# Attention: score passes over 64 rows a head, and another order of the passes within a chunk

### Which function is being tuned?

```python
batch, n_heads, seq, head_dim = (4, 8, 768, 48)
# attention, for each head:
for t in range(S):
    kt, vt, rt = (k[:, :, t], v[:, :, t], r[:, :, t])
    cur = np.einsum('bhd,bhe->bhde', u[None] * kt, vt)
    y[:, :, t] = np.einsum('bhd,bhde->bhe', rt, state + cur)
    state = w[None, :, :, None] * state + np.einsum('bhd,bhe->bhde', kt, vt)
# experts: x is y as (3072, 384)
skip_score = x @ w_skip
do_compute = skip_score > 0
...
logits = xc @ w_gate
e_idx = np.argmax(logits, axis=1)
...
out[do_compute] = xc + y
# last layer: h = x @ w_in; g = h * tanh(softplus(h)); g @ w_out
```

### What does the change do?

The score passes address rows 0 to 63 and 64 to 127 instead of 48 rows of each half; the rows added hold zeros. TensorE issues a chunk's passes in this order: half of the next chunk's scores, the state's addition, the gate of two chunks ago, transposes, output from the state, the even heads' output from the chunk, the other half of the next scores, the odd heads' output. Before it was: scores, the state's addition, transposes, output from the state, output from the chunk, gate of the chunk before. VectorE sums the state ahead of the decays, and masks last in each turn of its loop. The logits lie one slot further on in their PSUM bank.

```diff
--- before.py
+++ after.py
@@ -391,22 +391,22 @@
                     else:
                         with dve.If(b > 0):
                             result(b - 1, NC - 1)
+                    if c + 1 < NC:
+                        summed(b, c)
                     if c + 2 < NC:
                         decayed(b, c + 2)
+                    else:
+                        with dve.If(b < B - 1):
+                            decayed(b + 1, c + 2 - NC)
                     if c + 1 < NC:
-                        if c + 2 == NC:
-                            with dve.If(b < B - 1):
-                                decayed(b + 1, 0)
-                        masked(b, c + 1)
-                        summed(b, c)
                         decayed_rows(b, c + 1)
                         bonuses(b, c + 1)
+                        masked(b, c + 1)
                     else:
                         with dve.If(b < B - 1):
-                            decayed(b + 1, 1)
-                            masked(b + 1, 0)
                             decayed_rows(b + 1, 0)
                             bonuses(b + 1, 0)
+                            masked(b + 1, 0)
             result(B - 1, NC - 1)
 
         @block.scalar
@@ -470,15 +470,16 @@
             for s in x_stored:
                 pe.sem_inc(s, 16)
 
-            def scores(b, c):
+            def scores(b, c, qs):
                 i = b * NC + c
-                pe.wait_ge(dec_ready, done(i))
-                for g in range(2):
-                    pe.wait_ge(att_ready[g], done(i - 2))
-                for q in range(PAIRS):
+                if 0 in qs:
+                    pe.wait_ge(dec_ready, done(i))
+                    for g in range(2):
+                        pe.wait_ge(att_ready[g], done(i - 2))
+                for q in qs:
                     cols = slice(q * P, (q + 1) * P)
                     for g in range(2):
-                        rows = slice(g * SLOT, g * SLOT + D)
+                        rows = slice(g * SLOT, (g + 1) * SLOT)
                         mm = nc.tensor.matmul(ps_att[c % 2][g][:, cols], kT[rows, c % 2, cols], rT[rows, c % 3, cols],
                                               start=True, stop=True)
                         if q == PAIRS - 1:
@@ -504,12 +505,13 @@
                                           start=(q == 0), stop=False, skip_group_check=True)
                 mm.then_inc(state_read, 1)
 
-            def from_chunk(b, c):
+            def from_chunk(b, c, gs):
                 n = c % RING
                 i = b * NC + c
-                pe.wait_ge(rows_loaded[n], load_done(b, c))
-                pe.wait_ge(x_ready, done(i - 1))
-                for g in range(2):
+                if 0 in gs:
+                    pe.wait_ge(rows_loaded[n], load_done(b, c))
+                    pe.wait_ge(x_ready, done(i - 1))
+                for g in gs:
                     pe.wait_ge(att_ready[g], done(i))
                     for q in range(PAIRS):
                         h = 2 * q + g
@@ -517,7 +519,8 @@
                         mm = nc.tensor.matmul(ps_y[:, cols], att[:, c % 2, g, q * P:(q + 1) * P], rows_in[:, n, 2, cols],
                                               start=(c == 0 and g == 0 and q == 0), stop=(g == 1 and q == PAIRS - 1),
                                               skip_group_check=True)
-                mm.then_inc(y_done, 1)
+                if 1 in gs:
+                    mm.then_inc(y_done, 1)
 
             def turn_x(b, c):
                 i = b * NC + c
@@ -531,11 +534,18 @@
                 i = b * NC + c
                 pe.wait_ge(xT_ready, done(i))
                 for j in range(KT):
-                    mm = nc.tensor.matmul(ps_gate[:, bass.ds((i + 1) * G, G)], xT[:, c % 2, j * P:(j + 1) * P],
+                    mm = nc.tensor.matmul(ps_gate[:, bass.ds((i + 2) * G, G)], xT[:, c % 2, j * P:(j + 1) * P],
                                           gate_w[:, j, :], start=(j == 0), stop=(j == KT - 1))
                 mm.then_inc(gated, 1)
 
-            scores(0, 0)
+            def early(b, c):
+                scores(b, c, (0, 1))
+
+            def late(b, c):
+                scores(b, c, (2, 3))
+
+            early(0, 0)
+            late(0, 0)
             pe.wait_ge(pool_consts, 5)
             pe.wait_ge(k_grown, POW - 1)
             for q in range(PAIRS):
@@ -546,23 +556,30 @@
             with pe.Fori(0, B) as b:
                 for c in range(NC):
                     if c + 1 < NC:
-                        scores(b, c + 1)
+                        early(b, c + 1)
                         chunk_kv(b, c)
                     else:
                         with pe.If(b < B - 1):
-                            scores(b + 1, 0)
+                            early(b + 1, 0)
+                    if c > 1:
+                        gate(b, c - 2)
+                    else:
+                        with pe.If(b > 0):
+                            gate(b - 1, NC + c - 2)
                     if c > 0:
                         turn_x(b, c - 1)
                         from_state(b, c)
                     else:
                         with pe.If(b > 0):
                             turn_x(b - 1, NC - 1)
-                    from_chunk(b, c)
-                    if c > 0:
-                        gate(b, c - 1)
+                    from_chunk(b, c, (0,))
+                    if c + 1 < NC:
+                        late(b, c + 1)
                     else:
-                        with pe.If(b > 0):
-                            gate(b - 1, NC - 1)
+                        with pe.If(b < B - 1):
+                            late(b + 1, 0)
+                    from_chunk(b, c, (1,))
+            gate(B - 1, NC - 2)
             turn_x(B - 1, NC - 1)
             gate(B - 1, NC - 1)
         attention.close()
@@ -926,7 +943,7 @@
                     mm.then_inc(redo_turned, 1)
                     pe.wait_ge(redo_xT_ready, i + 1)
                     for j in range(KT):
-                        mm = nc.tensor.matmul(ps_gate[:, bass.ds((i + 1) * G, G)], redo_xT[:, j * P:(j + 1) * P],
+                        mm = nc.tensor.matmul(ps_gate[:, bass.ds((i + 2) * G, G)], redo_xT[:, j * P:(j + 1) * P],
                                               gate_w[:, j, :], start=(j == 0), stop=(j == KT - 1))
                     mm.then_inc(redo_gated, 1)
 
...
```

More of the change, by code:

```diff
@@ L1014, in _ @@
                 dve.wait_ge(redo_gated, NT)
-            logits = ps_gate[:, G:(NT + 1) * G].rearrange("p (i g) -> p i g", g=G)
+            logits = ps_gate[:, 2 * G:(NT + 2) * G].rearrange("p (i g) -> p i g", g=G)
             step(nc.vector.tensor_reduce(top[:], logits[:, :, 0:E], AX.X, ALU.max))
```

### What did one profiled run look like?

The page is one execution under the profiler, slowest core; times in us unless marked ns, Lnnn a source line. Parts: engine busy times, 40 slices in busy tenths (PEclk is TensorE's granted clock), DMA queues, the critical chain, the costliest instruction groups (busy, mean ns, idle before and its releaser), DMA issues.

```text
span 869.4 us, 12638 instructions
## 1 busy us (share of the span) xinstructions
PE 791.0 (91%) x4462; PEld 736.1 (85%) x4462; DVE 522.2 (60%) x589; ACT 424.0 (49%) x586; POOL 144.9 (17%) x155
## 2 busy tenths in 40 slices
PE   4899999999924999999398999999999999999997
PEld 3898999989913999999377889888898889888986
DVE  6544434454383767676326865776577666775676
ACT  2233223223302564455146757756666567656771
POOL 3444444454311122212100000000000000000000
PEclk9855655555656999999698999999999999999999
DMA  5445454445105666666310101100000010000101
GB/s 189 146 155 209 145 191 157 157 161 178 64 20 204 208 216 228 214 222 208 109 36 0 37 1 37 37 0 36 2 34 11 25 36 0 36 0 1 38 0 37
DMA packets 36826, 82.26 MB, mean 95 GB/s; under 512 B 4042, under 2 KB 22620, under 8 KB 36802
## 3 DMA queue, kind: packets, MB, share of 16 engines
q1 hardware_dynamic: 30096, 70.79, 23.9%
q0 software_dynamic: 2304, 6.23, 2.0%
q10 hardware_dynamic: 4402, 4.93, 1.6%
HBM read 70.21 MB, written 12.58 MB: 95 GB/s over the span
## 4 chain that ended last, share of the span: by engine, by line
PE 44%; DVE 4%; ACT 2%; issue 1%; ACTq 0%; DVEq 0%
PE ps_h L1319 7%; PE ps_h L1320 7%; PE ps_h L1321 7%; PE ps_res L1335 7%; PE ps_res L1336 7%; PE ps_res L1337 7%; PE ps_h L1310 1%; ACT h L1393 1%; DVE n L1447 1%; DVE n L1445 1%; DVE g_lo L1451 1%; ACT e L1397 0%; DVE g_hi L1449 0%; DVE e L1458 0%; DVE n L1462 0%
## 5 line engine op out<-in xcount | busy, mean ns | idle before, releaser
L1335 PE MATMUL ps_res<-both_hi,g_hi 128*128 128x384 f32 x352 | 120.8, 343 | 4.2 <-DVE g_lo L1437 4.2
L1393 ACT ACTIVATE h<-ps_h 128x512 f32<-128x512 f32 x96 | 56.7, 598 | 130.7 <-PE ps_h L1321 109.2
L1336 PE MATMUL ps_res<-both_lo,g_hi 128*128 128x384 f32 x352 | 120.3, 342 | 0.0
L1337 PE MATMUL ps_res<-both_hi,g_lo 128*128 128x384 f32 x352 | 120.1, 341 | 0.0
L1319 PE MATMUL ps_h<-x_hi,both_hi 128*128 128x512 f32 x288 | 115.0, 399 | 1.9 <-DVE x_lo L1423 1.4
L1320 PE MATMUL ps_h<-x_lo,both_hi 128*128 128x512 f32 x288 | 114.7, 398 | 0.0
L1321 PE MATMUL ps_h<-x_hi,both_lo 128*128 128x512 f32 x288 | 114.7, 398 | 0.0
L443 ACT ACTIVATE v_bonus<-rows_in,bonus 128x48 f32<-128x48 f32 x192 | 45.9, 321 | 136.5 <-DVE x_out L361 108.7
L1462 DVE SCALAR_TENSOR_TENSOR n<-e 128x2048 f32<-128x2048 f32 x24 | 55.0, 2292 | 45.6 <-ACT e L1397 45.6
L1458 DVE TENSOR_SCALAR e<-h 128x2048 f32<-128x2048 f32 x24 | 29.5, 1227 | 86.6 <-ACT h L1393 86.6
L318 DVE TENSOR_TENSOR rT<-turned_in,r_pow 128x512 f32<-128x512 f32 x24 | 17.4, 724 | 104.6 <-DMA turned_in<-in_turned_rk 103.0
(11 more groups left out here) (173 smaller groups left out, 1674.9 us busy)
## 6 DMA issues: line engine op xcount, KB each, us to landing
w_in<-in_moe_w SPq DMA_DIRECT2D x18, 1536.0 KB, 6.8
rows_in<-in_rows_rkv SPq DMA_DIRECT2D x24, 576.0 KB, 5.2
turned_in<-in_turned_rk SPq DMA_DIRECT2D x24, 512.0 KB, 4.0
w_stage<-in_w_pieces SPq DMA_DIRECT2D x24, 256.0 KB, 2.7
x_rows<-x_out ACTq DMA_DIRECT2D x24, 192.0 KB, 1.9
x<-x_rows SPq DMA_DIRECT2D x6, 768.0 KB, 4.6
out_rows<-res SPq DMA_DIRECT2D x24, 192.0 KB, 1.9
x_tok<-x_rows,rows_from POOLq DMA_INDIRECT x20, 4.8
```

Source lines behind the costliest of these rows:

```text
L1335: nc.tensor.matmul(dst, g_hi[:, q % 2, f, toks], wout_hi[:, at, :], start=lead, stop=False)
L1336: nc.tensor.matmul(dst, g_hi[:, q % 2, f, toks], wout_lo[:, at, :], start=False, stop=False)
L1337: mm = nc.tensor.matmul(dst, g_lo[:, q % 2, f, toks], wout_hi[:, at, :], start=False, stop=end)
L1393: nc.scalar.activation(h2[:, q % 2, f, :], ps_h2[f][:], ACT.Copy).then_inc(h2_ready[f], 1)
```

### How long did it take before?

| | |
|---|---|
| median of three runs | 874.46 us (868.15 to 875.83) |
| the profiled execution, time | 871.2 us |
| its span | 869.4 us |
| TensorE busy (matmul) | 791.0 us, 91% |
| VectorE, ScalarE, GpSimd busy | 522.2, 424.0, 144.9 us |
| mean granted TensorE clock | 0.864 |

### Faster or slower?

Slower: a run takes 3.1% more time than it did.

The changed kernel took 901.21 us (median of five runs, 891.37 to 901.76) against 871.46 us before (868.15 to 875.83): ratio 1.031, 95% interval 1.027 to 1.035. It is slower. The profiled execution took 891.37 us, its span is 889.6 us, and the mean granted clock over that span reads 0.840 (before: 0.864). It is the shortest of the five and 10 us under their median, so its trace shows 20 us of the 30 us of loss.

The account below looks back on a forecast made before the run. The prediction took TensorE at about half clock, and a second loop through VectorE, GpSimd and loads, to bound attention's 24 chunks. Savings of 22 to 43 us, taken as 36, gave 874 - 36 = 838 us, 8 in 10 between 812 and 870.

Parts of the forecast that it names:

- TensorE busy nearly throughout at about half clock: In attention TensorE is busy 58.94 of 60 us at clock 0.54; the 24 chunks take about 215 us, 9.0 each.
- A second loop through VectorE's late state sum, GpSimd and the loads: In attention, VectorE, GpSimd and SyncE's loads wait in turn, 9.9 us, holding a chunk near 9.5 us at high clock.
- 14.4 us over two chunks: That attention loop with the state sum ahead of decays and masks, ScalarE's 4.0 us included: 7.2 us a chunk.
- The high clock most of the time: In attention, spreading score passes and putting 9-column gate passes beside full ones was expected to keep TensorE's clock mostly high.
- 7.2 to 8.1 us a chunk: Attention chunk time after the change: 7.2 us at best, 8.1 with a quarter of chunks still near 10.7.
- 64 rows cost no columns: In attention's score passes, addressing 64 rows instead of 48 adds no columns on TensorE.
- Nothing is added to TensorE: In attention, the change was claimed to add no work to TensorE.
- The two-chunk wait of the gate is off the path: In attention, running the gate two chunks late was claimed to be off the path.
- The sum, 36 us saved of 24 chunks: Attention saving taken between 22 and 43 us: 874 - 36 = 838 us for the kernel.
- two sums of 22 and 43 us: Attention savings over 24 chunks: 43 us at 7.2 us a chunk, 22 us at 8.1, both from 9.0.
- The strongest way to the other side: In attention, mixed order denies TensorE the clock-raising dense stretch: 10.7 us a chunk, kernel 915 us; slower by over 1%: 0.12.

### Why was the prediction wrong?

It forecast 838 us within 812 to 870; the kernel took 901 us. The main cause of the outcome is the new place of the gate's 9-column passes, between the state's addition and the transposes. With them there TensorE of the changed kernel was held at a granted clock of 0.50 for the last 216 us of attention. That the place matters is shown in both directions. The kernel before with this move alone took 890.5 us, ratio 1.020 (1.013 to 1.028), at a granted clock of 0.50 for 60.00 busy us of 60. The changed kernel with those passes moved to the end of the chunk, and nothing else altered, took 843.1 us, ratio 0.969 (0.960 to 0.977). From 29 us to the end of attention its mean clock was 0.73, against 0.54 in the changed kernel and 0.59 before.

How the place does it is read from the traces: the passes break up a dense stretch (state addition, transposes, output from the state), and in the kernel before all nine rises from the low to the high clock fall within or just behind transposes and output from the state, eight of them with the state addition ahead. That it is the thinness of the gate's passes that counts was not tested with other passes. The place is also not the whole rule. The changed kernel with whole score and output passes, gate still in the middle, took 849 to 856 us in three of eleven runs and 874 to 886 us in the rest; the changed kernel itself never took less than 891 us in five. So the halves have a part in the loss where the gate is in the middle. With the gate at the end they do no such harm: both kernels with halves and the gate there took 843 and 853 us.

Point by point:

- **TensorE busy nearly throughout at about half clock.** Right in the main: 58.94 of 60 us at 0.54. The sum takes 10.7 us for a chunk at the low clock; no run shows that term itself. The trace of before has 10.80 us, those with the halves 11.3 us low and 6.1 to 6.4 us high. Two readings were off. The window of 24 to 36 us that it read as all high was low up to 28.8 us. The 24 chunks took 223.6 us (15.7 to 239.3 us), 9.3 us each, not 215 us and 9.0.
- **A second loop through VectorE's late state sum, GpSimd and the loads holds a chunk near 9.5 us even at the high clock.** Borne out in part. The terms it added give 9.9 us, more than the 9.3 us that a chunk took before, and in 36 to 216 us TensorE waited only 5.7 us for decayed keys; so the loop was not what set most chunks. The other loop time, 14.4 us over two chunks, is 9.9 plus 4.0 and 0.5 us that it does not name. With only the 64 rows TensorE had more high clock in its profile (0.67) but waited 26.4 us for decayed keys, and the time stayed at 0.995. With only VectorE's new order these waits were 4.7 us and the kernel took 862.7 us, ratio 0.985 (0.976 to 0.993). In the changed kernel VectorE's wait on the decay input fell from 92.5 us (36 to 216 us) to 6.4 us (36 to 240 us). At the low clock, where TensorE itself takes 10.8 us a chunk, with the halves 11.3 us, against the 9.9 us of this loop, it buys nothing.
- **The high clock most of the time, since the gate's passes stand beside full ones.** This is the step that failed, and with it the term of 7.2 to 8.1 us a chunk: the profiled execution took 10.3 us a chunk. The prediction looked at where the clock fell (behind chunk output, gate and scores) and took mixing as the cure. Where the clock rose it gave only as the way to the other side. Once high, the mixed order held for 15 us in a row in the changed kernel, at 6.38 us a chunk. The clock then fell at 45.8 us, in a 2.8 us wait of the score passes for their keys, behind a load, and with a gate in each dense stretch it did not return in 216 us. That the wait caused the fall is not shown by a run of its own; with whole passes and the gate in the middle another fall came in a wait of 2.6 us. The engine starts low in this trace, with the first score group of 2.08 us at 8.3 us, and being busy was not enough to raise the clock again, with 214.54 busy us of 216 at 0.50.
- **64 rows cost no columns.** Right: 16 records take 2.08 us at the low and 1.16 us at the high clock with 48 or 64 rows.
- **Nothing is added to TensorE.** Wrong in size: the same records in two halves cost 0.48 us a chunk at the low clock (11.28 against 10.80 us), by 24 chunks about 11 us. This is argued from the timelines; no run took the halves alone out of a kernel whose clock stayed the same. The nearest is the kernel before with only the gate moved, whole passes and a low clock: 890.5 us, 11 us under the changed kernel.
- **The two-chunk wait of the gate is off the path.** Right: with the gate late but at the end, 843.1 us; one chunk late at the end, 853.5 us.
- **The sum, 36 us saved of 24 chunks.** With the gate at the end the rest of the change saved 30 us (873.5 to 843.1), which is 8.2 us a chunk ((213 - 15.7) / 24). So the sum was about right for a clock that the changed kernel never kept. The 36 us itself was a choice between two sums of 22 and 43 us.
- **The strongest way to the other side** named the mechanism (the mixed order denies TensorE the stretch in which the clock rises) at 915 us and gave slower 0.12. It came true at 901 us. It priced a chunk 1.7 us above the mean of before. In the profiled executions, from the first full score pass at 15.7 us to the last gate pass the mean chunk went from 9.3 us ((239.3 - 15.7) / 24) to 10.3 us ((261.9 - 15.7) / 24), 23 us in all. It came out lower because the first chunks still had the high clock, the mean before was 9.3 and not 9.0 us, and of the six chunks of a sequence one has no output from the state and another no state addition. The medians lie 30 us apart, 1.2 us a chunk.

What stays open: why a gate two chunks late at the end beats one chunk late by 10 us, how much the 64 rows do for the clock by themselves, and why the kernel before with the gate moved stayed at 888 to 893 us in all four runs while the changed kernel with whole passes went down to 849 us; the two differ in the rows and in VectorE's order. The clock's record of one execution is a sample.

### What carries over to other kernels?

Where an engine is busy all the time at the low clock, as TensorE here for 214.54 us of 216 at 0.50, ask first where in the loop the clock rises, and keep that stretch unbroken. Here the thin passes (9 moving columns) did better at the end of the chunk than between wide ones, 843.1 against 901.2 us. A pass order that holds the high clock, as the mixed one did for 15 us, is worth little if it does not bring the clock back once it has fallen, as here for 216 us. Read the passes ahead of every rise and every fall in the trace before moving one.

### What did the runs show of the hardware?

- TensorE, busy for 214.54 of 216 us, stayed at a granted clock of 0.50 in the changed kernel. Nor was being busy a sign of the high clock with only the gate moved: it was 60.00 busy us of 60 at 0.50.
- A clock of 1.00 at the start of the trace was not the high clock: in the kernel before the windows read 1.00 up to 28.8 us while a score group took 2.08 us there and 1.16 us at the high clock. The length of a known group of passes told which it was.
- The place of three gate passes a chunk (six records, 1.34 us at the low clock) was worth 58 us with the rest of the change (901.2 against 843.1 us) and 17 us alone (890.5 against 873.5 us).
- Eight score records over half the array's rows between full passes cost about 0.15 us each time at the low clock beyond their share of the 2.01 us: (2.31 - 2.01) / 2.
- VectorE's decay of the keys took 1.49 us in the 16 of 24 places of the changed kernel where GpSimd's product for the state ran beside it, and 0.68 us in seven of the other eight (1.47 us once, beside a product for the bonus). In the changed kernel's timeline:

```profile
103.67 1.38 POOL L265 TENSOR_TENSOR state<-state_sum,decay 128x384 f32<-128x384 f32 x1 [5.55 <-DVE state_sum L339]
...
104.11 1.49 DVE L320 TENSOR_TENSOR kT<-turned_in,k_pow 128x512 f32<-128x512 f32 x1
```

It was off the path there: VectorE waited 52.1 us for scores, and the score passes waited 2.8 us for their keys in 36 to 240 us.
